# A tile's last downward products moved behind the next tile's second upward pair, with the attention preparation shifted between steps

**Profiler page.** One profiled execution on the slowest core, in us unless ns is written; L12 is line 12 of the kernel. 1 busy time (PEld: TensorE's weight loads), 2 busy tenths in 40 slices (PEclk: granted clock), 3 DMA queues, 4 the chain that ended last, 5 costly groups with the idle time before them and its releaser, 6 DMA issues.

```text
span 1008.9 us, 14507 instructions
## 1 busy us (share of the span) xinstructions
PE 912.0 (90%) x5442; PEld 828.5 (82%) x5442; DVE 607.4 (60%) x966; ACT 426.8 (42%) x618; POOL 70.4 (7%) x56
## 2 busy tenths in 40 slices
PE   0964839999999999999989999987999999999998
PEld 0533739988999888989889999987888888888887
DVE  5977978989989989989899723445121212121211
ACT  3152254673764664853854654667011111212011
POOL 0000000000000000000000000000222222222221
PEclk9985569999999999999999999999999999999999
DMA  9676074381470570560650630232101010101000
GB/s 338 227 201 176 20 205 110 106 196 55 137 207 13 152 192 10 169 176 13 196 145 12 174 78 12 72 124 79 32 1 63 1 63 0 62 0 63 1 32 32
DMA packets 98663, 99.52 MB, mean 99 GB/s; under 512 B 6944, under 2 KB 91936, under 8 KB 98592
## 3 DMA queue, kind: packets, MB, share of 16 engines
q1 hardware_dynamic: 98592, 98.59, 34.1%
HBM read 63.96 MB, written 29.88 MB: 93 GB/s over the span
## 4 chain that ended last, share of the span: by engine, by line
PE 47%; DVE 28%; DVEq 9%; ACT 8%; issue 4%; DMA 3%; ACTq 1%; SPq 0%
PE ps_p L1281 5%; PE ps_p L1282 5%; PE ps_p L1283 5%; DVE sp L1165 4%; DVEq L921 3%; PE ps L1469 3%; PE ps L1467 3%; PE ps L1468 3%; DVE g_l L1172 2%; DVE am L1119 2%; PE ps L1281 2%; PE ps L1283 2%; PE ps L1282 2%; PE ps_ay L1317 2%; DVE an L953 2%
## 5 line engine op out<-in xcount | busy, mean ns | idle before, releaser
L1281 PE MATMUL ps<-g_h,wo_h 128*128 128x384 f32 x384 | 133.5, 348 | 7.1 <-DVE g_l L1172 7.1
L629 POOL TENSOR_TENSOR abl<-ab,abh 128x512 fp32r<-128x512 f32 x48 | 69.5, 1447 | 931.7 <-DVE abh L1263 931.7
L1281 PE MATMUL ps_p<-x1h,win_h 128*128 128x384 f32 x336 | 117.3, 349 | 15.7 <-DVE sp L1165 15.3
L1283 PE MATMUL ps<-g_h,wo_l 128*128 128x384 f32 x384 | 129.4, 337 | 0.0
L1282 PE MATMUL ps<-g_l,wo_h 128*128 128x384 f32 x384 | 129.1, 336 | 0.0
L1283 PE MATMUL ps_p<-x1h,win_l 128*128 128x384 f32 x336 | 113.1, 337 | 0.0
L1282 PE MATMUL ps_p<-x1l,win_h 128*128 128x384 f32 x336 | 113.0, 336 | 0.0
L745 ACT ACTIVATE g_h<-sp 128x768 fp32r<-128x768 f32 (+1 forms) x71 | 55.5, 781 | 98.2 <-DVE sp L1165 98.2
L1317 PE MATMUL ps_ay<-stq,stk 96*128 96x128 f32 x384 | 57.5, 298 | 34.7 <-DMA vt<-in_v 13.3
L1254 DVE TENSOR_TENSOR ab<-ps_ay,bc 128x512 f32<-128x512 f32 x24 | 16.6, 693 | 117.0 <-ACT bc L892 117.0
L1317 PEld LDWEIGHTS ps_ay<-stq,stk 96*128 96x128 f32 x384 | 54.9, 211 | 35.9 <-issue 23.4
(11 more groups left out here) (147 smaller groups left out, 2053.4 us busy)
## 6 DMA issues: line engine op xcount, KB each, us to landing
qk_scr<-tt SPq DMA_DIRECT2D x16, 576.0 KB, 4.5
stq<-qk_scr SPq DMA_DIRECT2D x48, 192.0 KB, 4.8
qk_scr<-pp SPq DMA_DIRECT2D x16, 576.0 KB, 4.1
stk<-qk_scr SPq DMA_DIRECT2D x48, 192.0 KB, 4.6
an<-in_a_re SPq DMA_DIRECT2D x8, 576.0 KB, 4.1
an<-in_a_im SPq DMA_DIRECT2D x8, 576.0 KB, 5.2
qk<-in_q SPq DMA_DIRECT2D x8, 576.0 KB, 7.5
qk<-in_k SPq DMA_DIRECT2D x8, 576.0 KB, 8.7
```

Of the source, the lines that this page charges most:

```text
L629: tensor_tensor(abl[:, m % AR, :], ab[:, m % 2, :], abh[:, m % AR, :].bitcast(F32), ALU.subtract).then_inc(ab_lo, 1)
L1281: mm(o, wh, xh, start=start, stop=False)
L1283: return mm(o, wl, xh, start=False, stop=stop)
```

**Old kernel.**

- measured, median of 3: 1011.33 us (1008.62 to 1012.21)
- profiled execution: 1010.65 us, span 1008.9 us
- PE busy: 912.0 us, 90%
- DVE busy: 607.4 us, 60%
- ACT busy: 426.8 us, 42%
- from 320 to 380 us: PE 55.63, DVE 52.59, ACT 38.28 of 60 us
- granted clock, 200 to 620 us: 1.00

**Task.**

```python
mag = np.sqrt(a_re * a_re + a_im * a_im)
scale = np.minimum(mag, 0.999) / (mag + 1e-06)
a_re_n, a_im_n = (a_re * scale, a_im * scale)
for t in range(S):                      # S = 768; B = 4, H = 8, D = 48
    new_re = ar * S_re - ai * S_im      # ar, ai: a_re_n, a_im_n of token t
    new_im = ar * S_im + ai * S_re
    S_re, S_im = (new_re + kv, new_im)  # kv: outer product of k and v of token t
    y[:, :, t] = np.einsum('bhd,bhde->bhe', q[:, :, t], S_re)
x = y as (3072, 384)
h = x @ w_in                            # (384, 2048)
g = np.maximum(h, 0.0) + np.log1p(np.exp(-np.abs(h)))
x = g @ w_out                           # (2048, 384)
a = x @ w1; b = x @ w2                  # (384, 1024)
out = ((a * b) @ w3) @ w_out            # (1024, 1024), (1024, 384)
```

**Modification.** The last downward products of tile n (pair 7) are issued in step 0 of slot n+1, between the upward products of pair 1 and the scores. ACT copies ps_2 out inside the softplus of pair 1, after its Abs, and the first downward products wait for the copies bank by bank. On DVE the pieces of the preparation keep their order but stand elsewhere: Newton step, start of the scale and scale come in steps 6 and 7, `a` is cut in two halves, the runs, carries and `by` pieces move by about one piece, and in step 5 the mask stands ahead of the inverse. ACT squares the root ahead of the softplus of pair 7. No arithmetic is added or removed.

```diff
--- before.py
+++ after.py
@@ -730,7 +730,7 @@
                     buf = sp[:, j % 2, us, :]
                     eng.wait_ge(p_mm, after(n, j, us))
                     act(buf, ps_u[j][:, us, 0:T], ACT.Abs)
-                    if between is not None:
+                    if between is not None and us.start == 0:
                         between()
                     eng.drain()
                     act(buf, buf, ACT.Exp, scale=-1.0)
@@ -798,7 +798,7 @@
                 eng.wait_ge(w34_ld, 16)
                 act(w34h[:, :, :], w34l[:, :, :].bitcast(F32), ACT.Copy).then_inc(w34_hi, 1)
 
-            def slot(n, att, has_prep, nxt_prep, nxt=True, weights=False):
+            def slot(n, att, has_prep, nxt_prep, nxt=True, prev=True, weights=False):
                 split = not att
                 for j in range(NP1):
                     if att and 1 <= j <= NG:
@@ -808,11 +808,16 @@
                     if j < NP1 - 2:
 
                         def between():
+                            if prev and j == 0:
+
+                                eng.wait_ge(x1_lo, 2 * n + 2)
+                                x2_out(n - 1)
                             if has_prep and j == 4:
                                 prep_psquare(n + 2, 0)
-                            k_by_tokens(n + 1, j)
-
-                        softplus(n, j + 1, split, between if att else None)
+                            if att:
+                                k_by_tokens(n + 1, j)
+
+                        softplus(n, j + 1, split, between)
                         if has_prep and j == 4:
                             prep_psquare(n + 2, 1)
                         if nxt_prep and j == 5:
@@ -826,10 +831,10 @@
                             for part in range(2):
                                 y_loaded(n + 1, part)
                                 x1_high(n + 1, part)
+                        if nxt_prep:
+                            prep_root_square(n + 3)
                         softplus(n, j + 1, split)
                         g_high(n, j + 1, split)
-                        if nxt_prep:
-                            prep_root_square(n + 3)
                     elif nxt:
                         softplus(n + 1, 0, False)
                         g_high(n + 1, 0, False)
@@ -837,13 +842,10 @@
                         w2_high(j)
                     elif weights and j == 2 * G:
                         w34_high()
-
-                if nxt:
-                    eng.wait_ge(x1_lo, 2 * n + 4)
-                if not weights:
+                if not nxt and not weights:
                     x2_out(n)
 
-            slot(0, True, True, True)
+            slot(0, True, True, True, prev=False)
             for n in range(1, NT - 3):
                 slot(n, True, True, True)
             slot(NT - 3, True, True, False)
@@ -871,7 +873,7 @@
                     x1_high(n, 1)
                     softplus(n, 0, True)
                     g_high(n, 0, True)
-                    slot(n, False, False, False, nxt=False)
+                    slot(n, False, False, False, nxt=False, prev=False)
                 split_x2(0, 0)
 
             def out_tile(t, u):
@@ -949,9 +951,8 @@
                                         op0=ALU.add, op1=ALU.mult)
                 eng.drain()
 
-            def prep_a(m):
-                ve.scalar_tensor_tensor(out=an[:, :, :], in0=an[:, :, :], scalar=-1e-6,
-                                        in1=tr[:, :].unsqueeze(1).to_broadcast([P, 2, GT]), op0=ALU.mult, op1=ALU.mult)
+            def prep_a(m, c):
+                ve.scalar_tensor_tensor(out=an[:, c, :], in0=an[:, c, :], scalar=-1e-6, in1=tr[:, :], op0=ALU.mult, op1=ALU.mult)
                 eng.drain()
 
             def prep_run(i):
@@ -1046,8 +1047,8 @@
                         prep_scale_start(m)
                     elif piece == "scale":
                         prep_scale(m)
-                    elif piece == "a":
-                        prep_a(m)
+                    elif piece[0] == "a":
+                        prep_a(m, piece[1])
                     elif piece == "ends":
                         prep_carry_start(even)
                     elif piece == "p":
@@ -1075,10 +1076,10 @@
             by = [("by", c, part) for part in range(2) for c in range(2)]
 
 
-            before_mask = {0: ["scale", "a"], 1: steps("run", 3, 4, 5), 2: ["ends"] + steps("carry", 1, 2),
-                           3: steps("carry", 16, 32) + by[:2], 4: ["p"], 5: ["inverse"]}
-            after_mask = {0: steps("run", 1), 1: steps("run", 6), 2: steps("carry", 4), 3: by[2:3], 4: ["q"], 5: ["keys"]}
-            after_sum = {0: steps("run", 2), 1: steps("run", 7), 2: steps("carry", 8), 3: by[3:], 4: ["p2"], 5: []}
+            before_mask = {0: steps("a", 1), 1: steps("run", 3, 4), 2: steps("run", 7) + ["ends"] + steps("carry", 1),
+                           3: steps("carry", 8, 16, 32), 4: by[3:] + ["p"], 5: []}
+            after_mask = {0: steps("run", 1), 1: steps("run", 5), 2: steps("carry", 2), 3: by[:2], 4: ["q"], 5: ["inverse", "keys"]}
+            after_sum = {0: steps("run", 2), 1: steps("run", 6), 2: steps("carry", 4), 3: by[2:3], 4: ["p2"], 5: []}
 
             def raw_low(i):
 
@@ -1129,14 +1130,14 @@
             tokens_mask()
             prep(0, True, ["m2"])
             raw_low(0)
-            prep(0, True, ["newton", "scale start", "scale", "a"] + steps("run", 1, 2))
+            prep(0, True, ["newton", "scale start", "scale"] + steps("a", 0, 1) + steps("run", 1, 2))
             raw_low(1)
             prep(0, True, steps("run", 3, 4, 5, 6, 7))
             raw_low(2)
             prep(0, True, ["ends"] + steps("carry", 1, 2, 4))
             raw_low(3)
             prep(0, True, steps("carry", 8, 16, 32) + by + ["p", "q", "p2", "inverse", "keys", "keys end"], first=True)
-            prep(1, False, ["m2", "newton", "scale start", "scale", "a"])
+            prep(1, False, ["m2", "newton", "scale start", "scale"] + steps("a", 0, 1))
             for i in range(4, 7):
                 prep(1, False, steps("run", i - 3))
                 raw_low(i)
@@ -1173,9 +1174,8 @@
                                      ALU.subtract).then_inc(g_lo, us.stop - us.start)
 
             add_relu(0, 0, False)
-            prep(2, True, ["newton"])
+            prep(2, True, ["newton", "scale start", "scale"] + steps("a", 0))
             g_low(0, 0, False)
-            prep(2, True, ["scale start"])
 
             def slot(n, att, has_prep, nxt_prep, even, nxt=True, weights=False):
 
@@ -1191,23 +1191,27 @@
                         prep(n + 2, even, after_mask[j])
                     if j == 6 and nxt:
                         x1_low(n + 1)
+                    if nxt_prep and j == 6:
+                        prep(n + 3, not even, ["newton"])
                     if j < NP1 - 1:
                         add_relu(n, j + 1, split)
                     elif nxt:
+                        if nxt_prep:
+                            prep(n + 3, not even, ["scale"])
                         add_relu(n + 1, 0, False)
                     if has_prep and j < 6:
                         prep(n + 2, even, after_sum[j])
                     if nxt_prep and j == 5:
                         prep(n + 3, not even, ["m2"])
+                    if nxt_prep and j == 6:
+                        prep(n + 3, not even, ["scale start"])
                     if j < NP1 - 1:
                         g_low(n, j + 1, split)
                         if has_prep and j == 5:
                             prep(n + 2, even, ["keys end"])
-                        if nxt_prep and j == 6:
-                            prep(n + 3, not even, ["newton"])
                     elif nxt:
                         if nxt_prep:
-                            prep(n + 3, not even, ["scale start"])
+                            prep(n + 3, not even, steps("a", 0))
                         g_low(n + 1, 0, False)
                     if weights and j == 1:
                         eng.wait_ge(ok_cnt, 1)
@@ -1375,8 +1379,6 @@
 
             def down(n, j, split):
 
-                if j == 0:
-                    eng.wait_ge(x2_ev, G * n + G)
                 if split:
                     order = [(mo, u) for u in range(2) for mo in range(G)]
                 else:
@@ -1385,6 +1387,9 @@
                 for mo, u in order:
                     if split and mo == 0:
                         eng.wait_ge(g_lo, after(n, j, slice(0, u + 1)) + 4)
+
+                    if j == 0 and u == 0:
+                        eng.wait_ge(x2_ev, G * n + mo + 1)
                     ms_ = slice(P * mo, P * (mo + 1))
                     c = 2 * j + u
                     last = mm3(ps_2[:, mo, 0:T], wo_h[:, c, ms_], wo_l[:, c, ms_], g_h[:, j % GR, u, :],
@@ -1400,14 +1405,17 @@
                 eng.wait_ge(s_new, states(NT, 0))
                 mm(ps_k[0:1, 0:1], stats[:, 5 * NT:5 * NT + 1], ones[:, 0:1], start=True, stop=True).then_inc(ok_cnt, 1)
 
```

(11 more changed lines are left out.)

**Predicted.** PE and DVE were taken as nearly full, with PE's 18.5 us of waits the most recoverable. About 0.7 us for six tiles, 4 us, plus 1 us at each of two last boundaries made 6 us: 1005 us, range 997 to 1012.

**After the run.** About level: a run takes 0.39% less time than it did.

The changed kernel takes 1008.06 us (median of 20 executions), the kernel before 1011.7 us in the same session: ratio 0.9961, 95% interval 0.9953 to 0.997. That is 3.6 us less. One of the 20 executions took 3140.52 us; it is left out of the ratio, and its cause is open.

What follows compares the result with a forecast made beforehand.

Steps and rivals of the forecast that it cites:

- the room: Between 140 and 620 us PE waited 18.5 us, about 2.8 us a tile: the most the reordering could return.
- the gain of the first steps: From the tile boundary up to step 3: less DVE work between early sums removes PE's waits, a lead of 2 us a tile.
- the Newton step ahead of the sum of pair 7: In step 6 two operations of 1.36 us delay the sum that frees the hoisted pair's bank: 0.5 to 1 us returns.
- the mask: In step 5, ahead of the inverse, it must wait for the scores, delaying the sum of pair 6 by 0.4 to 1.0 us.
- step 4: One product of 1.35 us moves here, where DVE already ends last; DVE's slack in step 3 hides about 0.7 us.
- the 0.7 us a tile: Net gain for each of six tiles that prepare: 2 us gained, 1.2 to 1.4 us returned; 4 us together.
- the first tile: Not treated apart: counted among the six tiles that prepare, each forecast to gain about 0.7 us.
- the last two boundaries: Tile boundaries at the end of the kernel, which have no preparation: 1 us gained at each.
- The strongest way to the other side: Steps 4 to 6 add 1.35, 1.0 and 1.4 us to DVE's chain, six tiles lose 1 us each: 1017 us; slower 0.12.

**Why the direction was right and the gain smaller than forecast.**

**Main cause.** The change joins one part worth 14 us with two parts that cost 10. The last downward products moved behind the second upward pair, together with the Newton step and the scale taken ahead of the next tile's first sums, bring the kernel from about 1011.8 to 997.89 us: that is the time measured with these in place and the other two parts taken back. Moving the runs, carries and by pieces about one place later costs 3.6 us (1001.53 us with them, 997.89 us without, both with the mask put back). The mask ahead of the inverse costs 6.5 us (1008.06 us with it, 1001.53 us with it put back; put alone into the old kernel it made that 7.1 us slower, 1019.01 us). What is left is the measured 3.6 us. The three amounts are differences along one row of kernels and so must add up; only the mask was also measured in another surrounding. Of its 6.5 us the profiles give 4.3 us to the order itself and 1.6 us to one stretch of PE at a lower clock. The halves of `a` and ACT's earlier square of the root belong to the 14 us and were not measured alone.

**Neither half of the good part helps a tile that prepares by itself.** The products moved alone gave 1008.37 us, and the five full tiles stayed at a mean of 72.25 us: PE no longer stood at the boundary for the low part of g, but DVE ran without a pause up to the mask and the sum of pair 1, and PE stood 1.09 to 1.28 us for that mask instead. DVE's new order with the old order of PE gave 1028.15 us, the two costs of 10 us included: with the Newton step ahead of the sum of pair 7, the last downward products waited 2.63 us for the low part of g and then ran at half the clock, and DVE waited 3.24 us for the scores behind them. With both in place these products no longer wait, and with DVE's shorter stretch behind the boundary (in one tile 6.83 us instead of 9.48 us from the start of the sum of pair 0 to that of pair 1) PE does not wait ahead of pairs 2 and 3.

**Right: the room.** The forecast took PE's waits, 18.5 us in the middle of the kernel or about 2.8 us a tile, as the most that could come back. The fastest kernel measured, that of 997.89 us, has a mean full tile of 69.92 us against 72.28 us, 2.36 us less.

**Right in mechanism, mis-sized: the gain of the first steps.** The forecast said that with less for DVE to do behind the boundary the waits for the sums of pairs 1 and 2 go, and put the gain at 2 us a tile up to step 3. Those waits, 0.39 to 1.17 us each in the five full tiles, are gone. By the starts of the upward products, pair 0 to pair 5 became 2.3 to 2.9 us shorter in these tiles, 2.6 us on average, and that already contains the new wait of the next paragraph: without it the gain is 3.2 us.

**Right: the Newton step ahead of the sum of pair 7.** The forecast said that it holds back the bank for the moved pair and that 0.5 to 1 us of wait returns. PE waits 0.58 to 0.61 us for that sum ahead of pair 1 in each of the five full tiles, where the kernel before had no wait.

**Right in mechanism: the mask.** The forecast said that the mask ahead of the inverse waits for the scores and delays the sum of pair 6 by 0.4 to 1.0 us. In the four full tiles that ran at full clock throughout that step grew by 0.55 to 1.07 us, and with the mask put back it fell to 9.77 us. DVE's row shows it: the mask at 488.17 us had 1.99 us of idle time ahead of it, ended by PE's scores, where the kernel with the mask put back starts the inverse after 1.45 us, ended by ACT, and finds the scores done when it reaches the mask.

**Right: step 4.** A piece of 1.35 us more in step 4, of which slack hides about 0.7 us, was forecast to cost the rest. That step grew by 0.47 to 0.81 us in the full tiles, and with the old places it took 9.44 us again. Before I measured that kernel I had come to think that steps 1 to 3 win as much as step 4 loses, since DVE's work between the two sums is the same; the 3.6 us refuted it. Against the old places, the new ones shorten pairs 2 to 5 by 0.4 to 0.7 us in three of the five full tiles and by nothing in the other two and in the first, where PE has no wait left to lose there. The piece left for later then delays a sum for which PE does wait: 0.45 to 0.8 us in every full tile, and 1.4 us in the first.

**Partly luck: the 0.7 us a tile.** The forecast set 1.2 to 1.4 us returned against 2 us gained. Its own terms (1.35 us moved into step 4, 0.4 to 1.0 us for the mask, 0.5 to 1 us for the Newton step, less 0.7 us of slack) add up to 1.55 to 2.65 us, which leaves between a gain of 0.45 us and a loss of 0.65 us. The five full tiles returned 0.6 us in step 4, 0.9 us at the mask and 0.6 us at the Newton step, 2.1 us, and 0.3 us on average through the lower clock. The gain was too small by about as much, 2 us against 3.2 us, and the two errors cancel: 0.8 us a tile (72.28 to 71.49 us).

**Wrong: the first tile.** The forecast gave every one of six preparing tiles 0.7 us, but the first one lost 1.3 us (83.05 to 84.33 us). There PE stands 12 to 13 us for the load of v, DVE gets ahead, and the kernel before had no wait for sums in its first steps: nothing to win, while the losses behind pair 5 (8.51 to 9.93 us and 9.78 to 10.31 us) are paid in full. These 2.0 us, and 1.0 us ahead of the first upward products, which is not shown to come from the change, are more than what separates the 6 us forecast from 3.6 us; the full tiles and the last two boundaries gave 0.8 us more than forecast in sum, in spite of the stretch at a lower clock, 1.6 us. The gain of 0.39% fell into the band within 0.5%, which had been given 0.35, and not into the one beyond it, which had 0.53.

**Right: the last two boundaries.** 1 us each was forecast; the tile without preparation became 1.08 us shorter and the last one 1.26 us.

**Not counted: the price of cutting `a` in two.** One product of 2304 elements takes 2.56 us, each half 1.36 us. The Trainium skill, page "VectorE: DVE Perf Modes", section "The TRN2 errata — SBUF-src ops pay a fixed extra latency per instruction", says that a DVE operation on SBUF pays a fixed cost, and gives (N + 151)/0.96 ns for an fp32 tensor-tensor. By that an operation of 1152 elements takes 1.36 us and the cut adds 0.16 us, an estimate; the trace agrees (2.56 us and twice 1.36 us, though `a` is a scalar-tensor-tensor), and with the drain between them it shows more: in the prologue the next operation starts 2.63 us behind the start of `a` before and 2.87 us behind it in the changed kernel.

**The strongest way to the other side** was that steps 4 to 6 add their full amounts (1.35, 1.0 and 1.4 us) and the lead is lost: 1017 us. The costs came at 0.6, 0.9 and 0.6 us, and the lead was worth more. The kernel with DVE's new order and without the moved products did lose the lead, at 1028.15 us, but mainly by what that path did not name: the wait at the boundary and the lower clock behind it.

**What to carry to other kernels.**

Where two engines take turns and both are nearly full, look for the longest stretch that each runs without a pause; here a wait removed on one engine came back at the other's next handover until that stretch was shortened in the same change. An operation that waits for the other engine belongs behind work that is ready earlier, even if its result is wanted first: here the inverse was ready while the mask was not, and the order cost 6.5 us, about 4 us of it directly. Spread pieces by which handover has slack in the time of the full pattern, and look apart at the first tile, which is in another pattern.

**What the runs showed of the hardware.**

PE's granted clock can fall during short waits, in single tiles. The windows of the changed kernel around the first matmul after a wait of 1.59 us (window, length, busy times, then the granted clock ahead of the DMA share and GB/s):

```profile
335.60:339.60 4.00, 2.42 (x25) 1.91 (x23) 4.00 (x5) 2.52 (x3) 0.00 (x0) 1.00 0.74 243
339.60:343.30 3.70, 3.69 (x12) 3.69 (x13) 2.18 (x2) 3.49 (x5) 0.00 (x0) 0.54 1.04 384
343.30:347.30 4.00, 4.00 (x28) 4.00 (x27) 1.79 (x2) 2.53 (x4) 0.00 (x0) 1.00 0.27 77
```

A granted clock of 0.54 over the window of 3.7 us is the lower of the two levels, 1.2 GHz, for nearly all of it; matmuls start 0.32 us apart instead of 0.17 us, and 18 of them take 4.97 us instead of 3.4 us, so it costs 1.6 us. The mask order put into the old kernel alone shows the same behind a wait of 1.86 us:

```profile
352.20:355.90 3.70, 3.65 (x12) 3.65 (x13) 3.54 (x3) 3.38 (x4) 0.00 (x0) 0.54 0.63 142
```

The profiles of the kernel before, of the one with the mask put back and of the best one show none in the five full tiles, that of the products moved alone two, behind pairs of waits (1.27 and 0.89 us, and 1.28 and 0.45 us, each pair within 3 us; these tiles are no longer than before), and that of DVE's order alone one at each boundary, behind 2.6 us, and one behind 1.59 us. But waits of 1.87 us, as at 494.17 us in the changed kernel, also passed at full clock, and so did a pair of 1.27 and 0.89 us in another tile of the products moved alone, so the length of one wait does not decide it, and with one profile of each kernel a rule is not shown. The Trainium skill, page "TensorE: Matmul & The Clock Gate", section "HAM oscillation — how this bites in real kernels", says that waits between stretches of matmuls can throttle the engine again, so that the next ones start cold; these rows agree, for waits on DVE rather than on a DMA.
